# Adding the probabilities of own and neighbouring keys into one block a head

## The chip, the cores and the metric

The kernel runs on one core of one Trainium2 chip. The metric is device time in microseconds (us) of one execution. Before the change the median of 3 runs is 890.19 us (889.38 to 891.42). Five engines work beside each other: PE (TensorE, matmuls; PEld are its weight loads), DVE (VectorE), ACT (ScalarE), POOL (GpSimd) and SP (SyncE, which only issues DMAs here). PE writes to PSUM; DVE and ACT read it.

## The reference

Three layers one behind the other: attention with a window and a few sink keys, a dense layer with a softmax-like gate and a layer norm, and a mixture of experts with one expert per token. The change is in the first alone:

```python
# q, k, v: (4, 8, 768, 64): batch, heads, sequence, head size; n_sink 4, window 128
scores = scale * np.matmul(q, k.transpose(0, 1, 3, 2))
is_sink = pos[None, :] < int(n_sink)
rel = pos[:, None] - pos[None, :]
in_window = (rel >= 0) & (rel < int(window))
scores = np.where(is_sink | in_window, scores, -1000000000.0)
a = np.exp(scores - np.max(scores, axis=-1, keepdims=True))
a = a / (np.sum(a, axis=-1, keepdims=True) + 1e-09)
out = np.matmul(a, v)
# then _moe_ref: h = x @ w_in; solu = h * softmax(h); layer norm; @ w_out
# then _moe2_ref: gate, expert_idx = argmax, relu(x @ w1[e]) @ w2[e] * gate
```

A query at place i of its tile of 128 sees the own tile's keys 0 to i and the previous tile's keys i+1 to 127. So for each query the two sets of places do not overlap.

## The kernel before

The kernel has two stages. The second (from about 525 us of the span) loops over the experts, and nothing in it is touched. The first works through 24 tiles of 128 tokens (4 batches of 6 tiles, `NQ` = 6), written as a software pipeline by hand: every engine has a function `iteration(t, ...)` which lists its instructions in the order in which they run, and semaphores join the engines. An iteration t does the attention of tile a = t+1, the first dense matmul of tile t (`m1`, 24 matmuls of 512 columns), and the second of tile t-1 (`m2`, 48 of 260 columns). In line numbers of the profile:

- `qk` (L1216, L1217): for each of 8 heads, scores against 260 keys: 128 of the previous tile, 4 sinks, 128 of the own tile. For a batch's first tile the previous keys are masked away; for tile 0 they are zeros.
- `mask_scores` (L857, DVE) adds the mask, with the row's maximum; `exps` (L605, ACT) takes exp and the sum; `invert` (L866, L874, DVE) gives 1/sum; `normalise` (L450, POOL) multiplies 260 columns a head by it.
- `flip` (L1226, L1227, PE): two transposes of 128x128 a head (previous and own block), in four groups of two heads. Each group fills the PSUM bank `PT`, which `move_pt` (L613, ACT) copies to SBUF as `pts`; the next group waits for that copy (`pt_out`).
- `pv` (L1241, L1243, PE): previous values by previous probabilities plus own values by own probabilities, into `OT`. Each of these f32 matmuls shows as two instructions. `vt` is double-buffered: the last and this tile's values. `sinks` (L1257) adds the sink keys' part.
- `solu` (L908 to L921, DVE) and `norm_solu` (L467, L469, L473, POOL) are the dense layer's gate and norm; `flip_solu` (L1318) transposes the result into `HB`, `move_lT` (L655, ACT) and `lT_lower` (L925, DVE) split it into a high and a low part. The next `m1` writes `HB` again and so waits for `lT_lower(t, 0)`, and for `move_x` (L636, ACT).
- `split_q_low` (L976, DVE) and `split_low` (L444, POOL) make the low parts of the queries and keys of coming tiles. SP loads keys, queries and values in a fixed order; the values of a tile are loaded as soon as the `pv` that used the same buffer last is done (`weighted`).

On DVE the order around the change is: `solu` with `invert(3)` inside, `weigh`, `split_q_low`, `lT_lower(t, 0)`, `x_low`. On POOL: four `normalise`, `copy_sinks`, `norm_solu`, `send_row`, `split_low`.

## Time and profile before

| | |
|---|---|
| median of 3 runs | 890.19 us (889.38 to 891.42) |
| the profiled execution | 890.03 us, of which the traced span is 888.3 us |
| PE busy in the span | 833.9 us (94%), granted clock 0.975 on average |
| DVE, ACT, POOL busy | 458.8, 465.8, 371.7 us |
| the steady tiles, for instance 205.73 to 224.67 us | 18.94 us a tile |

The page's chain of work that ended last lies to 80% on PE. In the stretch from 60 to 465 us, 21 tiles go by in the steady rhythm and the granted clock is 1.00. A busy PE alone says little, since matmul ends are modelled; what tells is that PE hardly waits for anyone there.

### The profile page before, as it was taken

The numbers are of one execution on the slowest core, as the hardware profiler recorded it, in microseconds if no ns is written. First come the engines' busy times: TensorE is split into PE (matmuls) and PEld (weight loads), VectorE is DVE, ScalarE is ACT, GpSimd is POOL, SyncE is SP. The second block draws the span as 40 slices with busy tenths as digits, with TensorE's granted clock in tenths as the row PEclk, the third lists the DMA queues.
The fourth block names the chain that finished last, engine by engine and source line by source line (L and its number), as shares of the span: only waits on it lengthen the run. The fifth ranks groups of instructions, "written<-read, shape, count | busy, mean of one in ns | idle before, by whom it ended". The sixth has DMA issues, their size and how long they took to land.

```text
span 888.3 us, 17276 instructions
## 1 busy us (share of the span) xinstructions
PE 833.9 (94%) x5349; PEld 710.8 (80%) x5350; DVE 458.8 (52%) x1553; ACT 465.8 (52%) x1063; POOL 371.7 (42%) x498
## 2 busy tenths in 40 slices
PE   3899999999999999999997479999999999999995
PEld 2679888999888999888996458888888888887884
DVE  4776677776677776776776541232321412345220
ACT  5665666665666665666654243342432633556221
POOL 5875655556655556555543403030040400307100
PEclk9899999999999999999999679999999999999998
DMA  9742343332334223433105294161251711634110
GB/s 277 208 110 62 81 112 94 86 73 73 89 98 113 74 73 73 106 88 82 26 24 202 72 339 169 40 223 47 70 195 36 233 36 42 224 111 139 47 38 21
DMA packets 39022, 95.63 MB, mean 108 GB/s; under 512 B 5677, under 2 KB 7725, under 8 KB 38960
## 3 DMA queue, kind: packets, MB, share of 16 engines
q1 hardware_dynamic: 30624, 74.62, 30.0%
q0 software_dynamic: 4160, 12.61, 3.6%
q10 hardware_dynamic: 4176, 7.63, 3.1%
q8 instruction: 31, 0.51, 0.3%
q14 instruction: 31, 0.25, 0.1%
HBM read 80.14 MB, written 15.76 MB: 108 GB/s over the span
## 4 chain that ended last, share of the span: by engine, by line
PE 80%; DVE 5%; ACT 5%; issue 3%; POOL 2%; DMA 2%; SPq 1%; ACTq 1%; POOLq 0%; DVEq 0%
PE XB L1303 15%; PE HB L1431 14%; PE HB L1277 14%; PE bank L1453 12%; PE bank L1457 6%; PE bank L1241 3%; PE bank L1441 3%; PE bank L1226 2%; PE bank L1243 2%; PE bank L1227 2%; DVE LTl L925 2%; PE HB L1318 2%; PE bank L1216 2%; PE bank L1217 2%; ACT LTh L655 2%
## 5 line engine op out<-in xcount | busy, mean ns | idle before, releaser
L450 POOL TENSOR_SCALAR prob<-prob,rinv 128x260 f32<-128x260 f32 x192 | 91.2, 487 | 173.9 <-DVE rinv L874 173.9
L562 POOL DMA_INDIRECT out<-yr,ids x28 | 28.3, 1011 | 225.6 <-issue 225.3
L605 ACT ACTIVATE prob<-prob,nmax 128x260 f32<-128x260 f32 x192 | 96.8, 507 | 42.8 <-DVE nmax L857 41.0
L1187 DVE TENSOR_TENSOR hTl<-bank,hTh 128x512 fp32r<-128x512 f32 x56 | 38.0, 689 | 152.8 <-ACT hTh L821 149.8
L539 POOL TENSOR_TENSOR WL<-est,WH 128x1024 fp32r<-128x1024 f32 x24 | 58.5, 2465 | 71.1 <-ACT WH L685 71.0
L816 ACT ACTIVATE hbuf<-HB 128x512 f32<-128x512 f32 x56 | 33.4, 596 | 85.1 <-PE HB L1431 85.1
L613 ACT COPY pts<-bank 128x512 f32<-128x512 f32 x96 | 55.9, 582 | 41.7 <-PE bank L1227 41.4
L857 DVE CUSTOM_DVE_ANT_0 prob<-bank,mask 128x260 f32<-128x260 f32 x192 | 74.6, 425 | 4.2 <-PE bank L1217 3.0
L1019 DVE TENSOR_TENSOR WL<-est,WH 128x1024 fp32r<-128x1024 f32 x40 | 50.2, 1287 | 51.4 <-ACT WH L685 51.2
L925 DVE TENSOR_TENSOR LTl<-HB,LTh 128x512 fp32r<-128x512 f32 x48 | 33.1, 689 | 84.3 <-ACT LTh L655 84.3
L685 ACT CAST WH<-est 128x1024 fp32r<-128x1024 f32 x64 | 63.2, 1046 | 21.6 <-issue 12.7
L834 ACT ACTIVATE yr<-bank,gates 128x512 f32 x28 | 19.3, 689 | 103.7 <-PE bank L1457 103.7
L1216 PE MATMUL bank<-KH,qs 128*128 128x260 f32 x192 | 57.9, 322 | 10.7 <-DVE qs L976 10.5
L1453 PE MATMUL bank<-WH,hTh 128*128 128x512 f32 x224 | 64.2, 409 | 0.0
L1431 PE MATMUL HB<-WH,x2h 128*128 128x512 f32 x224 | 62.3, 400 | 1.6 <-DVE x2l L1170 1.6
L1431 PE MATMUL HB<-WL,x2h 128*128 128x512 f32 x224 | 62.2, 400 | 0.0
L1453 PE MATMUL bank<-WL,hTh 128*128 128x512 f32 x224 | 62.0, 399 | 0.0
L1431 PE MATMUL HB<-WH,x2l 128*128 128x512 f32 x224 | 61.7, 397 | 0.0
L444 POOL TENSOR_TENSOR KL<-kraw,KH 128x1056 fp32r<-128x1056 f32 x24 | 59.2, 2466 | 4.7 <-ACT KH L592 4.1
L1303 PE MATMUL XB<-WOL,LTh 128*128 128x260 f32 x384 | 60.2, 291 | 0.0
L1303 PE MATMUL XB<-WOH,LTl 128*128 128x260 f32 x384 | 60.2, 290 | 0.0
L1277 PE MATMUL HB<-WIH,xTh 128*128 128x512 f32 x192 | 54.0, 403 | 4.3 <-DVE LTl L925 4.1
(169 smaller groups left out, 2085.2 us busy)
## 6 DMA issues: line engine op xcount, KB each, us to landing
est<-w SPq DMA_DIRECT2D x64, 512.0 KB, 5.0
kraw<-kT SPq DMA_DIRECT2D x48, 264.0 KB, 4.3
qraw<-qT SPq DMA_DIRECT2D x48, 256.0 KB, 5.0
xs<-routed ACTq DMA_DIRECT2D x29, 257.0 KB, 2.7
vt<-v SPq DMA_DIRECT2D x24, 256.0 KB, 3.1
routed<-padrow SPq DMA_DIRECT2D x8, 257.0 KB, 3.4
wst<-w_in SPq DMA_DIRECT2D x4, 512.0 KB, 6.8
wso<-w_out SPq DMA_DIRECT2D x4, 512.0 KB, 6.7
```

The source lines that it names most:

```text
L444: pool.tensor_tensor(KL[:, :, cols], kraw[par][:, :, :], KH[:, :, cols], ALU.subtract).then_inc(k_low, 1)
L450: pool.tensor_scalar(prob[:, h, :], prob[:, h, :], rinv[:, h:h + 1], 1.0, ALU.mult, ALU.mult).then_inc(normed, 1)
L539: pool.tensor_tensor(WL[par][:, c, :], est[c][:, :], WH[par][:, c, :], ALU.subtract).then_inc(ew_lowp, 1)
L605: act.activation(prob[:, h, :], prob[:, h, :], ACT.Exp, bias=nmax[:, h:h + 1], scale=-1.0, accum_out=esum[:, h, 0:1]).then_inc(exped, 1)
L613: act.copy(pts[:, p, :], PT[:, :]).then_inc(pt_out, 1)
L685: act.copy(WH[par][:, c, :], est[c][:, :]).then_inc(ew_high, 1)
L857: dve.tensor_tensor_reduce(out=prob[:, h, :], in0=S[h % 2][:, 0:WIN], in1=mask[:, min(i, NMASK - 1), :], scale=-SCALE, scalar=3e38, op0=AL ...
L1216: pe.matmul(S[h % 2][:, 0:WIN], qs[par][:, h, :], KH[:, h, window_of(i)], start=True, stop=False)
L1277: op = pe.matmul(HB[:, n * DM:n * DM + DM], x[:, P * c:P * c + P], w[:, c, n * DM:n * DM + DM], start=(k, c) == ("hh", 0), stop=(k, c) == ...
L1303: op = pe.matmul(XB[:, n, 0:XH], x[:, P * c:P * c + P], w[:, c, n * XH:n * XH + XH], start=(k, c) == ("hh", 0), stop=(k, c) == ("lh", FC - 1))
L1431: op = pe.matmul(HB[:, n * DM:n * DM + DM], x[:, P * c:P * c + P], w[par][:, c, n * DM:n * DM + DM], start=(k, c) == ("hh", 0), stop=(k, c ...
L1453: pe.matmul(OT[:, :], hTh[:, P * f:P * f + P], w[:, DC + f // 2, (f % 2) * DM:(f % 2) * DM + DM], start=(j == 0 and k == "hh" and c == 0), ...
```

## The change

For each pair of heads POOL now adds the previous tile's block of probabilities onto the own tile's block (`merged`), before it normalises 132 instead of 260 columns a head. So there is one block a head to transpose: `flip` goes from 16 to 8 transposes a tile, in two groups of four heads. With the merged block M, the own values Vo and the previous Vp, the output is Vo·M plus (Vp − Vo)·M where only keys above the query's place count. So three things are added: `v_differ` (POOL) replaces the previous tile's values by Vp − Vo; `keep_prev` (DVE) multiplies the transposed block from PSUM by a 0/1 matrix `below` into a second block of `pts`; ACT's `move_pt` copies the whole block, twice a tile instead of four times. `pv` still has two matmuls a head.

For a batch's first tile (`lone`, tiles 0, 6, 12 and 18) nothing of a neighbour is computed: 132 columns of scores, mask and exp, no merge, no `v_differ`, no `keep_prev`, and one matmul a head in `pv`. The zeros ahead of the first keys go (`KCOL` is 128 smaller, and three memsets of DVE at the start with it).

`split_q_low` gets a wait for the end of `norm_solu`.

```diff
             def normalise(a, p):
 
+                pool.wait_ge(exped, H * a + 2 * p + 2)
+                both = slice(2 * p, 2 * p + 2)
+                if not lone(a):
+                    pool.tensor_tensor(prob[:, both, P + NS:WIN], prob[:, both, P + NS:WIN], prob[:, both, 0:P], ALU.add).then_inc(merged, 1)
+                    pool.wait_ge(merged, HP * paired(a) + p + 1)
                 pool.wait_ge(inverse, HP * a + p + 1)
                 for h in (2 * p, 2 * p + 1):
-                    pool.tensor_scalar(prob[:, h, :], prob[:, h, :], rinv[:, h:h + 1], 1.0, ALU.mult, ALU.mult).then_inc(normed, 1)
+                    pool.tensor_scalar(prob[:, h, P:WIN], prob[:, h, P:WIN], rinv[:, h:h + 1], 1.0, ALU.mult, ALU.mult).then_inc(normed, 1)
+
+            def v_differ(a, par):
+
+                pool.wait_ge(v_in[par], 16 * (a // 2 + 1))
+                pool.wait_ge(weighted, HP * a)
+                pool.tensor_tensor(vt[1 - par][:, :], vt[1 - par][:, :], vt[par][:, :], ALU.subtract).then_inc(v_step, 1)
...
+            def keep_prev(a, p):
+
+                if a == 1:
+                    dve.wait_ge(below_made, 2)
+                dve.wait_ge(pt_out, 2 * a + p + 1)
+                heads = lambda x: x.rearrange("k (h q) -> k h q", h=4)
+                dve.tensor_tensor(heads(pts[:, 2 * p + 1, :]), heads(PT[:, :]),
+                                  below[:, None, :].to_broadcast([P, 4, P]), ALU.mult).then_inc(pt_prev, 1)
...
             def flip(a, p):
 
-                if HP * a + p > 0:
-                    pe.wait_ge(pt_out, HP * a + p)
-                for j in range(2):
-                    h = 2 * p + j
+                if lone(a if p else a - 1) and 2 * a + p > 0:
+                    pe.wait_ge(pt_out, 2 * a + p)
+                elif 2 * a + p > 0:
+                    pe.wait_ge(pt_prev, 2 * paired(a) + p)
+                for j in range(4):
+                    h = 4 * p + j
                     pe.wait_ge(normed, H * a + h + 1)
-                    pe.transpose(PT[:, 2 * j * P:2 * j * P + P], prob[:, h, 0:P], ident[:, :])
-                    op = pe.transpose(PT[:, (2 * j + 1) * P:(2 * j + 2) * P], prob[:, h, P + NS:WIN], ident[:, :])
+                    op = pe.transpose(PT[:, j * P:j * P + P], prob[:, h, P + NS:WIN], ident[:, :])
                 op.then_inc(transposed, 1)
...
                 if att and i is not None:
+                    if moe:
+
+                        dve.wait_ge(lnp_step, LNP_STEPS * t + 4)
                     split_q_low(t + 2, par)
```

PE, within one steady tile, from the two last matmuls of `m1` on: `bank<-ident,prob` are the transposes, `bank<-KH,qs` and `bank<-KL,qs` the scores, `XB<-WO..` is `m2`. Before:

```order
L1312 MATMUL XB<-onehot,tri 128x8 [waits lg_step]
L1313 MATMUL XB<-seen,ones 128x8
L1226 MATMUL bank<-ident,prob 128x128 [waits normed,pt_out]
L1227 MATMUL bank<-ident,prob 128x128
L1226 MATMUL bank<-ident,prob 128x128 [waits normed]
L1227 MATMUL bank<-ident,prob 128x128
L1216 MATMUL bank<-KH,qs 128x260 [waits masked]
L1217 MATMUL bank<-KL,qs 128x260
```

The same place now:

```order
L1366 MATMUL XB<-onehot,tri 128x8 [waits lg_step]
L1367 MATMUL XB<-seen,ones 128x8
L1273 MATMUL bank<-ident,prob 128x128 [waits normed,pt_prev]
L1273 MATMUL bank<-ident,prob 128x128 [waits normed] x3
L1261 MATMUL bank<-KH,qs 128x260 [waits masked]
L1262 MATMUL bank<-KL,qs 128x260
```

Four transposes stand there as before, but they are those of heads 0 to 3, one each; the group of heads 0 and 1 that stood ahead of the third pair's scores is gone, and so is the one inside `m2` after 18 of its matmuls. What the bank waits for is now DVE's `keep_prev` (`pt_prev`) instead of ACT's copy.

DVE, the end of a steady tile: `lnst` and `ubuf` belong to the gate and the norm, `qs` is `split_q_low`, `LTl` is `lT_lower`. Before:

```order
L866 TENSOR_REDUCE rden<-esum 128x2 [waits exped]
L874 RECIPROCAL rinv<-rden 128x2 [waits normed,inv_step]
L914 BN_STATS lnst<-ubuf 128x6 [waits ln_step]
L916 BN_STATS lnst<-ubuf 128x6 [waits ln_step]
L917 TENSOR_SCALAR lnst<-lnst 128x1
L919 BN_AGGR lnst<-lnst 128x2 [waits ln_step]
L921 TENSOR_TENSOR lnst<-lnst 128x1 [waits ln_step]
L953 TENSOR_SCALAR lgst<-lgst 128x1 [waits gate_exp]
L955 COPY xrow<-tokid 128x1 [waits lg_step]
L956 RECIPROCAL xrow<-lgst 128x1
L976 TENSOR_TENSOR qs<-qraw,qs 64x1024 [waits q_high]
L925 TENSOR_TENSOR LTl<-HB,LTh 128x512 [waits lT_high]
```

Now, from the reciprocal on:

```order
L906 RECIPROCAL rinv<-rden 128x2 [waits normed,inv_step]
L914 TENSOR_TENSOR pts<-bank,below 128x512 [waits pt_out]
L957 BN_STATS lnst<-ubuf 128x6 [waits ln_step]
L959 BN_STATS lnst<-ubuf 128x6 [waits ln_step]
L960 TENSOR_SCALAR lnst<-lnst 128x1
L962 BN_AGGR lnst<-lnst 128x2 [waits ln_step]
L964 TENSOR_TENSOR lnst<-lnst 128x1 [waits ln_step]
L996 TENSOR_SCALAR lgst<-lgst 128x1 [waits gate_exp]
L998 COPY xrow<-tokid 128x1 [waits lg_step]
L999 RECIPROCAL xrow<-lgst 128x1
L914 TENSOR_TENSOR pts<-bank,below 128x512 [waits pt_out]
L1019 TENSOR_TENSOR qs<-qraw,qs 64x1024 [waits q_high,lnp_step]
```

One `keep_prev` stands ahead of the statistics, the other ahead of `split_q_low`, and `split_q_low` now also waits for `lnp_step`, which POOL raises at the end of `norm_solu`.

POOL, the head of a steady tile: `vt` is `v_differ`, `prob<-prob` the merge. Before:

```order
L444 TENSOR_TENSOR KL<-kraw,KH 128x8x132 [waits k_high]
L450 TENSOR_SCALAR prob<-prob,rinv 128x260 [waits inverse]
L450 TENSOR_SCALAR prob<-prob,rinv 128x260
L450 TENSOR_SCALAR prob<-prob,rinv 128x260 [waits inverse]
L450 TENSOR_SCALAR prob<-prob,rinv 128x260
```

The same place now:

```order
L467 TENSOR_TENSOR KL<-kraw,KH 128x8x132 [waits k_high]
L484 TENSOR_TENSOR vt<-vt 128x512 [waits weighted,v_in1]
L474 TENSOR_TENSOR prob<-prob 128x2x128 [waits exped]
L478 TENSOR_SCALAR prob<-prob,rinv 128x132 [waits inverse,merged]
L478 TENSOR_SCALAR prob<-prob,rinv 128x132
L474 TENSOR_TENSOR prob<-prob 128x2x128 [waits exped]
L478 TENSOR_SCALAR prob<-prob,rinv 128x132 [waits inverse,merged]
```

Each pair's normalising is led by one addition of 2x128 columns, and the tile by one subtraction of 512.

## Rows read from the trace of the kernel before

**Rows 1.** The page, part 1: engine, busy us (share), instructions.

```profile
PE 833.9 (94%) x5349; PEld 710.8 (80%) x5350; DVE 458.8 (52%) x1553; ACT 465.8 (52%) x1063; POOL 371.7 (42%) x498
```

**Rows 2.** Who waited for whom from 60 to 465 us: in total, times, longest.

```profile
PE HB L1277 <- DVE LTl L925: 3.3, 21, 0.2
PE bank L1226 <- POOL prob L450: 0.6, 1, 0.6
```

**Rows 3.** The chain that ended last, 205 to 226 us: start, us, what.

```profile
205.73 2.99 PE HB L1277 x12
208.71 0.12 PE bank L1216
...
210.56 0.11 PE bank L1226
...
220.64 0.38 PE bank L1241 x4
...
222.59 0.60 PE HB L1318 x4
...
223.22 0.60 ACT LTh L655
...
223.84 0.70 DVE LTl L925
...
224.67 1.38 PE HB L1277 x5
```

**Rows 4.** Groups of instructions of PE: busy us, mean ns, idle before.

```profile
L1226 PE MATMUL bank<-ident,prob 128*128 128x128 f32 x192 | 50.0, 285 | 5.2 <-POOL prob L450 3.8 <-ACT pts L613 1.2
L1241 PE MATMUL bank<-pts,vt 128*64 128x128 f32 x384 | 43.3, 288 | 0.0
```

**Rows 5.** PE in order of time, 200 to 222 us: start, us, instruction.

```profile
203.99 0.65 PE L1257 MATMUL bank<-sinkpT,vs 128*128 128x128 f32 x4
204.47 0.62 PE L1318 MATMUL HB<-ident,ubuf 128*128 128x128 f32 x4
...
212.78 0.31 PE L1226 MATMUL bank<-ident,prob 128*128 128x128 f32 x1
```

**Rows 6.** POOL in order of time, 205 to 226 us.

```profile
211.42 0.95 POOL L450 TENSOR_SCALAR prob<-prob,rinv 128x260 f32<-128x260 f32 x2 [2.32 <-DVE rinv L874]
...
218.40 0.25 POOL L461 TENSOR_TENSOR sinkp<-prob,sinkp 128x32 f32<-128x32 f32 x1
218.61 0.57 POOL L467 TENSOR_TENSOR pw<-lnst,half 128x1 f32<-128x1 f32 x1
219.28 0.95 POOL L469 TENSOR_SCALAR pw<-lnst,pw 128x1 f32<-128x1 f32 x1
220.33 1.52 POOL L473 TENSOR_SCALAR ubuf<-ubuf,pw 128x512 f32<-128x512 f32 x2
...
223.18 2.47 POOL L444 TENSOR_TENSOR KL<-kraw,KH 128x1056 fp32r<-128x1056 f32 x1
```

**Rows 7.** DVE in order of time, 205 to 226 us.

```profile
218.36 0.16 DVE L921 TENSOR_TENSOR lnst<-lnst 128x1 f32<-128x1 f32 x1
...
218.87 1.22 DVE L976 TENSOR_TENSOR qs<-qraw,qs 64x1024 fp32r<-64x1024 f32 x1
```

**Rows 8.** ACT in order of time, 205 to 226 us.

```profile
210.75 0.19 ACT L605 ACTIVATION_READ_ACCUMULATOR prob<-prob,nmax 128x1 f32 x1
```

**Rows 9.** POOL in order of time, 0 to 66 us (the first tiles).

```profile
21.82 1.40 POOL L459 CAST sinkp<-prob 128x32 fp32r<-128x32 f32 x2
...
48.19 0.27 POOL L469 TENSOR_SCALAR pw<-lnst,pw 128x1 f32<-128x1 f32 x1
...
50.40 4.76 POOL L486 TENSOR_TENSOR WOL<-wso,WOH 128x1024 fp32r<-128x1024 f32 x2
55.15 0.93 POOL L450 TENSOR_SCALAR prob<-prob,rinv 128x260 f32<-128x260 f32 x2
```

**Rows 10.** PE in order of time, 60 to 82 us.

```profile
60.42 0.30 PE L1226 MATMUL bank<-ident,prob 128*128 128x128 f32 x1 [0.60 <-POOL prob L450]
```

**Rows 11.** The tile `vt`: its loads, from issue to landing.

```profile
DMA to landing us min/median/max: 2.6/3.1/5.1
```

More of the change, by code:

```diff
@@ L94, in pipeline_kernel @@
         mask = sb(one, "mask", [P, NMASK, WIN], BF16)
+        below = sb(one, "below", [P, P], BF16)
         attn_end = nc.sbuf_base
@@ L251, in masks_made, with lone, paired @@
         def masks_made(i):
-            return 4 + 4 * (i + 1) + min(i + 1, 2)
+            return 4 + sum((4, 5, 4)[:i + 1])
+        def lone(a):
+            return a % NQ == 0
+        def paired(a):
+            return a - -(-a // NQ)
         SINK_STEPS = 3
@@ L266, in window_of, with scored @@
         def window_of(i):
-            return bass.ds(i * STEP, WIN)
+            return bass.ds(i * STEP - P, WIN) if i > 0 else bass.ds(0, STEP)
+        def scored(a):
+            return slice(P if lone(a) else 0, WIN)
         @block.sync
@@ L421, in make_routing, with make_below @@
+            def make_below():
+                pool.memset(below[:, :], 1.0).then_inc(below_made, 1)
+                pool.wait_ge(below_made, 1)
+                pool.affine_select(out=below[:, :], in_=below[:, :], compare_op=ALU.is_gt, fill=0.0,
+                                   base=0, pattern=[[-1, P]], channel_multiplier=1).then_inc(below_made, 1)
             def make_routing():
@@ L493, in iteration @@
                 if att:
+                    if not lone(t + 1):
+                        v_differ(t + 1, 1 - par)
                     normalise(t + 1, 0)
@@ L709, in iteration @@
                 if att:
+                    exps(t + 1, 2)
                     move_pt(t + 1, 0)
-                    exps(t + 1, 2)
                     if i == 1:
@@ L728, in iteration @@
                     exps(t + 1, 3)
-                    if first:
-                        move_pt(t + 1, 2)
                     if i is not None:
@@ L736, in iteration @@
                         split_k_high(t + 3, 1 - par, ahead)
-                    if not first:
-                        move_pt(t + 1, 2)
+                    move_pt(t + 1, 1)
                     if second:
                         out_high(2)
-                    move_pt(t + 1, 3)
                     move_sinks(t + 1)
@@ L912, in solu @@
                     invert(t + 1, 3)
+                    if not lone(t + 1):
+                        keep_prev(t + 1, 0)
                 dve.wait_ge(ln_step, at + 1)
@@ L1068, in iteration @@
                     weigh(t - 2, par)
+                if att and not lone(t + 1):
+                    keep_prev(t + 1, 1)
                 if last:
@@ L1240, in pv @@
                     dst = OT[D * j:D * j + D, P * p:P * p + P]
-                    pe.matmul(dst, vt[1 - par][:, h * D:h * D + D], pts[:, p, 2 * j * P:2 * j * P + P],
-                              start=(p == 0), stop=False, skip_group_check=True)
-                    op = pe.matmul(dst, vt[par][:, h * D:h * D + D], pts[:, p, (2 * j + 1) * P:(2 * j + 2) * P],
-                                   start=False, stop=False, skip_group_check=True)
+                    cols = slice((h % 4) * P, (h % 4) * P + P)
+                    if not lone(a):
+                        pe.matmul(dst, vt[1 - par][:, h * D:h * D + D], pts[:, 2 * (p // 2) + 1, cols],
+                                  start=(p == 0), stop=False, skip_group_check=True)
+                    op = pe.matmul(dst, vt[par][:, h * D:h * D + D], pts[:, 2 * (p // 2), cols],
+                                   start=(p == 0 and lone(a)), stop=False, skip_group_check=True)
                 op.then_inc(weighted, 1)
```

87 lines of the change are left out of this document (43 added, 44 removed).

## The prediction

> **What bounds the kernel now.** I read the page's busy shares first: PE 94%, the others at half that [rows 1]. A busy PE need not be the bound, so next come the waits in the steady stretch from 60 to 465 us. The reader should see how little is there: in 21 tiles PE waits 3.3 us for `lT_lower` at the head of a tile, some 0.16 us each time, and once 0.6 us for POOL's probabilities [rows 2]. Then the chain that ended last, over one tile: from the start of `m1` at 205.73 us to the next at 224.67 it never leaves PE but for one short piece at the end, transposes of the gated tile, ACT's copy (0.60), DVE's subtraction (0.70) [rows 3]. So the steady tile of 18.94 us is PE's own instruction stream. Taking instructions from it shortens the tile one for one until another chain becomes longest. The second stage is not touched; it begins when the last attention tile is done, so a shift of the first stage should pass on whole.
>
> **PE's savings.** A transpose takes 0.11 us on the chain [rows 3]; its 285 ns in the groups is latency, not spacing [rows 4]. Eight of sixteen go: 0.88 us a tile, 0.87 by unrounded starts; I take 0.87. For a lone tile eight of sixteen `pv` matmuls go as well. The `pv` part runs from 220.64 to 222.59 [rows 3], with some 0.17 for its start, for 32 records (384 of L1241 over 24 tiles is 16 a tile, and as many of L1243 [rows 4]): 0.055 a record, sixteen records fewer, 0.88 us.
>
> The scores of a lone tile have 132 columns instead of 260 of an f32r matmul that takes 0.12 [rows 3]. The nearest row of that size is `sinks`, f32r with 128 columns: four start at 203.99 and the next work at 204.47, 0.12 each [rows 5]. So I take no gain. Bounds: by columns it would be 0.06 for each of 16 matmuls in three steady lone tiles, 2.9 us less; on the other side nothing beyond the 0.12 seen.
>
> The Trainium skill ("TensorE: Matmul & The Clock Gate", section "Back-to-back issue gap") gives about 81 ns a matmul for a sustained stream with 128 columns. By that the eight transposes would be worth 0.65 us a tile, and 21 tiles 4.6 us less than by the row; the row measures 0.11 here, and the sum goes by it.
>
> **What is added on POOL.** An addition of 2x128 columns with two inputs is not in the trace. Two-input rows: 32 columns 0.25 us, 1056 columns 2.47 us [rows 6], so 2.17 ns a column, and 0.74 us for 256; bounds 0.54 (no fixed part) and 1.2 (if the strided pair of blocks runs at half rate). `v_differ`, 512 columns, by the same line 1.29 us. Normalising goes from 0.475 us (0.95 for two [rows 6]) to 0.33 at 132 columns, by the slope to the 0.76 of 512 columns. Per tile: 4 x 0.74 + 1.29 − 8 x 0.145 = +3.1 us, on an engine that is busy 42% of the span [rows 1]. What counts is whether it comes late anywhere.
>
> The Trainium skill ("GPSIMD Engine Reference", section "Engine selection") advises VectorE for elementwise adds, GpSimd being about 2x slower with two inputs. The rows agree on the rate (1024 extra columns cost 2.22 us), and DVE would need less than half; the rule would decide only if POOL were late.
>
> *Heads 2 and 3 at the first group.* Their exp ends at 210.94 [rows 8] and does not move. Before, the reciprocals let POOL go at 211.42 and end at 212.37, PE taking them at 212.78 [rows 5, 6]. Now: merge 211.02 to 211.76, normalise 211.85 to 212.5. PE arrives 0.44 earlier, at 212.34, but with heads 0 to 2 first; the fourth transpose is due at 212.67. A fit with 0.1 to spare. At the end of `m2` the last group has about 0.4.
>
> *`v_differ`.* The values land 3.1 us after issue [rows 11], issued when `pv` ends, some 2 us ahead of `m1`: landed about 1.1 us into the tile, differed by 2.4, merge and normalise of pair 0 by 3.9. PE wants it at 6.6. Hidden, unless a load takes over 5.5 us.
>
> **What is added on DVE, and the moved wait.** `keep_prev` reads PSUM like `lT_lower`, 0.70 us [rows 3], 0.60 when pipelined. The first stands in front of the norm's statistics, so the statistics, at 218.52 before [rows 7], end at 218.52 − 0.44 (scores and `m1` are earlier by the dropped first group) + 0.60 = 218.68. Then POOL: the power 0.57, then L469. That one took 0.95 here and 0.27 in the second tile [rows 6, 9]; here it runs from 219.28 to 220.23, and DVE's `split_q_low`, with two SBUF inputs, from 218.87 to 220.09 [rows 7]. POOL seems to be held until DVE's instruction ends. The new wait takes the two apart, so I take 0.27: both halves of `ubuf` (1.52) are done at 221.32, where before they were at 221.85. The power and gaps are as in rows 6. Bound: if it stays at 0.95, 222.0.
>
> Behind that wait DVE has `split_q_low` (1.22, done at 222.62) and behind it `lT_lower`. PE reaches the gated tile's transposes at 222.59 − 0.87 = 221.72 [rows 3], needs the first half of `ubuf` (220.57): 1.1 us to spare. ACT's copy ends at 223.82 − 0.87, about 222.95 [rows 3], so DVE is free 0.33 us before it is needed, and the next `m1` starts at 223.80 instead of 224.67. The queries' low part is also wanted, by the next tile's first scores, at about 222.95; 0.3 to spare again. For a lone tile everything on POOL and DVE is lighter and PE is 0.88 earlier: about even. So all of 0.87 arrives, with margins of 0.1 to 0.3 us at three places; I charge 0.05 us a tile for them. The second `keep_prev` and the query load behind the later `split_q_low` meet idle time.
>
> **The first tiles.** Up to about 60 us POOL and ACT bound. In iteration −1 shorter masks, exps and one ACT copy less ahead of the last exps bring the sinks' copy (21.82 [rows 9]) about 2.0 us forward. Then it is given back: POOL works without a gap, with the weights' low parts up to 55.15 [rows 9], and the merges add 0.57 for each of three pairs. `scale_out(3)`, `take_wprime` and `lT_lower` now stand behind a `split_q_low` that waits, so the second `m1` starts some 1.3 us later than before. `v_differ` and the merges before the group that waited 0.60 at 60.42 [rows 10] leave it about 0.7 late. With the group of that tile that goes (0.43) and no further wait, the stretch up to 73 us ends at about +0.1. Bounds −3 (the early gain stays) and +3 (POOL's merges at their upper bound).
>
> **Sum.** 21 steady tiles x 0.87 = 18.3. Three lone tiles in them x 0.88 = 2.6. Small waits −21 x 0.05 = −1.1. First tiles −0.1. Together 19.7 us off the profiled execution's own 890.03 us: 870.3. Its 890.03 lies 0.16 under the median of the runs, which is nothing here. Forecast 870 us.
>
> **Rivals.**
> (B) *A margin is missing in each tile.* If the merge takes 1.0 instead of 0.74, heads 2 and 3 are late by 0.15; if L469 stays at 0.95, `split_q_low` ends at 223.3 and the next `m1` starts 0.35 late. Either gives back 0.15 to 0.5 us a tile: 0.3 x 21 = 6.3, 876.5 us. For it: the margins are thin. Against: they are worked out on the conservative side.
> (C) *The new wait makes DVE and POOL the longest chain; slower than before.* m1 of the next tile comes at the end of `norm_solu` + 0.08 + 1.22 + 0.70 + 0.14. Each slip beyond 0.33 us is paid 21 times. It loses the gain at a slip of 1.3 us; merges at 1.2 us and a POOL held by other DVE work could bring 1.4: 870 + 21 x 1.07 = 892.5 us. Against: POOL stood idle for 2.32 us ahead of a pair [rows 6], and a merge fits in there.
> (D) *More.* The lone tiles' scores gain by columns and the first tiles keep their 2 us: 865.5 us. Against: `sinks` [rows 5].
> (E) *The gain is eaten exactly,* 890 us: nothing speaks for it.
> The Trainium skill ("GPSIMD Engine Reference", section "Specifications") says that the engine's SBUF interfaces are shared with VectorE, with contention from instructions with two SBUF inputs; rows 6, 7 and 9 agree (0.95 against 0.27 us).
>
> **Chances.** Forecast 0.58, B 0.25, C 0.06, D 0.08, E 0.03. The range holds the forecast with its bounds and nearly all of B and D: 864.5 to 880. About 0.2% (1.8 us) is what a measurement tells from no change here; faster by more than that 0.91, within it 0.03, slower 0.06.
>
> **What would show it.** Steady tiles of 18.1 us and lone ones of 17.2; PE's waits in the steady stretch still under 0.4 us a tile; L469 at 0.27; the merge at 0.74 and `v_differ` at 1.3; the second `m1` at about 53.4 us; the second stage's length unchanged. The forecast is wrong if PE waits at its first group of transposes for POOL, or at the head of `m1` for `lT_lower` longer than 0.16, with `split_q_low` just before.

## The result and the profile after

The changed kernel takes 881.9 us (881.33 to 884.03, 4 runs), beside 890.81 us (889.38 to 891.56, 4 runs) of the kernel before on the same chip: a ratio of 0.9908, 95% interval 0.9893 to 0.9924. It is faster, by 8.9 us. The forecast was 20 us, and the time lies above the range of 864.5 to 880. The profiled execution has a span of 879.7 us at a mean granted clock of 0.977, where before it was 888.3 at 0.975; so the clock over the whole span is no part of the answer.

Where it went is read from the starts of `m1`, one a tile (t = 0 to 23), in the PE timelines of both kernels:

| | before | after | change | forecast |
|---|---|---|---|---|
| `m1` of t = 1 | 52.11 | 56.61 | +4.5 | +1.3 |
| `m1` of t = 2 | 72.88 | 79.53 | +6.65 | +0.1 |
| from there to `m1` of t = 23 | 398.51 | 383.87 | −14.64 | −19.8 |
| from there to the end of the span | 416.91 | 416.30 | −0.6 | 0 |
| span | 888.3 | 879.7 | −8.6 | −19.7 |

So there are two misses: 6.5 us in the first tiles and 5.2 us in the 21 tiles that follow. Most steady tiles came to 18.43 us instead of 18.07 (those behind a lone tile to 18.24, and the first two and the last of them to 18.07 to 18.11); the three lone ones to 17.76, 17.98 and 17.74. The last difference of the table says little: from `m1` of t = 23 to the end of the span the thirteen traces of this case have 415.1 to 418.1 us.

The changed kernel's page, part 1 (engine, busy us, share, instructions):

```profile
PE 819.0 (93%) x5093; PEld 689.3 (78%) x5094; DVE 489.8 (56%) x1590; ACT 439.2 (50%) x1015; POOL 439.4 (50%) x599
```

Against [rows 1] POOL has 68 us more, DVE 31 more, PE 15 less. The waits of PE from 60 to 465 us (in total, times, longest):

```profile
PE HB L1331 <- DVE LTl L968: 3.6, 18, 0.6
PE bank L1261 <- issue: 2.6, 4, 1.7
```

This view looks as harmless as [rows 2]. The steady loss isn't in it, because it lies under the records of the transposes before it, which overlap; it is in the chain of waits. The changed kernel's chain, one steady tile (start, us, what):

```profile
207.16 3.00 PE HB L1331 x12
...
213.92 0.49 PE bank L1273 x3
...
214.44 0.33 PE bank L1273
...
219.57 0.43 PE bank L1273 x4
```

Four transposes cost 0.43 us in the second group (219.57) and 0.84 in the first: the fourth, which needs the normalised block of head 3, starts late. That is the first margin of the prediction ("a fit with 0.1 to spare"). POOL in the same tile (start, us, instruction, idle before):

```profile
209.23 1.31 POOL L484 TENSOR_TENSOR vt<-vt 128x512 f32<-128x512 f32 x1
210.48 0.75 POOL L474 TENSOR_TENSOR prob<-prob 128x256 f32<-128x256 f32 x1
...
212.82 0.74 POOL L474 TENSOR_TENSOR prob<-prob 128x256 f32<-128x256 f32 x1 [0.76 <-ACT prob L642]
213.66 0.73 POOL L478 TENSOR_SCALAR prob<-prob,rinv 128x132 f32<-128x132 f32 x2
...
221.08 0.27 POOL L503 TENSOR_SCALAR pw<-lnst,pw 128x1 f32<-128x1 f32 x1
...
223.14 2.06 POOL L514 DMA_INDIRECT routed<-xrow,posu  x1 [0.17 <-issue]
```

POOL waited 0.76 us for ACT ahead of the merge of heads 2 and 3, so it isn't POOL's load that makes it late: ACT's exps are late, and they are late from DVE. DVE in the same tile:

```profile
210.65 0.61 DVE L990 TENSOR_SCALAR onehot<-iota,lgst 128x8 bf16<-128x8 f32 x1
211.18 0.41 DVE L889 CUSTOM_DVE_ANT_0 prob<-bank,mask 128x260 f32<-128x260 f32 x1
...
216.20 0.16 DVE L1013 TENSOR_TENSOR seen<-seen,onehot 128x8 bf16<-128x8 bf16 x1
...
223.00 1.22 DVE L1019 TENSOR_TENSOR qs<-qraw,qs 64x1024 fp32r<-64x1024 f32 x1 [1.65 <-POOL ubuf L507]
```

`onehot` is 8 columns wide and took 0.61 us. It ends at 211.26, with POOL's merge (211.23). The mask of head 2 stands right behind it, 4.02 us after `m1`. In the kernel before, both are quicker (DVE in order of time, 209 us and 48 us):

```profile
209.21 0.23 DVE L947 TENSOR_SCALAR onehot<-iota,lgst 128x8 bf16<-128x8 f32 x1
209.36 0.43 DVE L857 CUSTOM_DVE_ANT_0 prob<-bank,mask 128x260 f32<-128x260 f32 x1
...
48.30 0.89 DVE L994 TENSOR_SCALAR wso<-wso,gcol 128x512 f32<-128x512 f32 x2 [0.86 <-DMA wso<-w_out]
```

There that mask is 3.63 us after `m1` (205.73), 0.39 less. The changed kernel's own tiles show that it is this one instruction. `onehot` starts 3.49 us after `m1` in each steady one. From t = 2 and t = 3 no merge runs when it starts, it takes 0.23 us, and the tiles are the 18.09 and 18.07 us of the forecast. From t = 4, 6, 7 and 8 it takes 0.79, 0.42, 0.63 and 0.60 us, and the tiles are 18.61, 18.24, 18.44 and 18.42. In all 18 steady tiles, what `onehot` takes beyond 0.23 us the tile takes beyond 18.1, to within 0.06 us. POOL of the kernel before, in the same tile:

```profile
208.15 0.94 POOL L450 TENSOR_SCALAR prob<-prob,rinv 128x260 f32<-128x260 f32 x2 [1.44 <-DVE rinv L874]
...
222.02 1.12 POOL L480 DMA_INDIRECT routed<-xrow,posu  x1 [0.17 <-issue]
```

POOL was done at 209.09, just ahead of `onehot`. And `send_row`, 1.12 us there, took 2.06 in the changed kernel (223.14): it ran beside `split_q_low`, which the added wait had put there.

The first tiles show the same pattern, larger. DVE of the changed kernel:

```profile
48.07 1.32 DVE L1037 TENSOR_SCALAR wso<-wso,gcol 128x512 f32<-128x512 f32 x2
50.06 1.22 DVE L1019 TENSOR_TENSOR qs<-qraw,qs 64x1024 fp32r<-64x1024 f32 x1 [0.67 <-POOL ubuf L507]
51.31 2.87 DVE L1037 TENSOR_SCALAR wso<-wso,gcol 128x512 f32<-128x512 f32 x2
...
55.78 0.69 DVE L968 TENSOR_TENSOR LTl<-HB,LTh 128x512 fp32r<-128x512 f32 x1 [0.29 <-ACT LTh L692]
```

and POOL and PE beside it:

```profile
48.06 1.96 POOL L507 TENSOR_SCALAR ubuf<-ubuf,pw 128x512 f32<-128x512 f32 x2
50.55 2.96 POOL L520 TENSOR_TENSOR WOL<-wso,WOH 128x1024 fp32r<-128x1024 f32 x1 [0.52 <-ACT WOH L716]
```

```profile
56.61 1.74 PE L1331 MATMUL HB<-WIH,xTh 128*128 128x512 f32 x4 [2.27 <-DVE LTl L968]
58.15 1.91 PE L1331 MATMUL HB<-WIL,xTh 128*128 128x512 f32 x4
```

`scale_out(3)` took 2.87 us instead of 0.89, beside POOL's subtraction for `WOL`. ACT's `WOH`, `LTh`, DVE's `LTl` and the second `m1` follow it. PE had then waited 2.27 us, and ran at a lower granted clock: 1.9 us for four matmuls that take 1.0 at full clock. The windows of the changed kernel (window, us, busy of PE, PEld, DVE, ACT, POOL, granted clock, DMA share, GB/s):

```profile
56.00:66.00 10.00, 9.07 (x42) 7.07 (x42) 6.55 (x29) 3.88 (x11) 7.75 (x8) 0.83 0.24 60
```

Before, the same window has 1.00. The mean of 0.83 is a stretch at 1.2 GHz (57.0 to 60.4 us) within 2.4.

### The profile page after: what moved, and what is told of

The parts are those of the page before. It is cut to its first block, busy times and chain, and to the rows that moved or that the text cites. A ratio compares the mean times of both kernels' runs of the same rounds, so it can differ in the third digit from the quotient of the medians.

```text
span 879.7 us, 16899 instructions
## 1 busy us (share of the span) xinstructions
PE 819.0 (93%) x5093; PEld 689.3 (78%) x5094; DVE 489.8 (56%) x1590; ACT 439.2 (50%) x1015; POOL 439.4 (50%) x599
## 4 chain that ended last, share of the span: by engine, by line
PE 78%; DVE 6%; ACT 4%; issue 4%; POOL 3%; DMA 2%; SPq 1%; ACTq 1%; POOLq 0%; DVEq 0%
PE XB L1357 15%; PE HB L1478 15%; PE HB L1331 14%; PE bank L1500 12%; PE bank L1504 6%; PE bank L1273 3%; PE bank L1488 3%; PE bank L1295 2%; PE bank L1297 2%; PE bank L1261 2%; PE bank L1262 2%; PE HB L1372 2%; DVE LTl L968 2%; ACT LTh L692 1%; ACT WH L722 1%
## 5 line engine op out<-in xcount | busy, mean ns | idle before, releaser
L599 POOL DMA_INDIRECT out<-yr,ids x28 | 28.3, 1010 | 225.6 <-issue 225.3
L642 ACT ACTIVATE prob<-prob,nmax 128x260 f32<-128x260 f32 (+1 forms) x192 | 93.4, 489 | 65.5 <-DVE nmax L889 65.5
L478 POOL TENSOR_SCALAR prob<-prob,rinv 128x132 f32<-128x132 f32 x192 | 70.0, 377 | 36.6 <-DVE rinv L906 28.7
L474 POOL TENSOR_TENSOR prob<-prob 128x256 f32<-128x256 f32 x80 | 59.1, 739 | 51.0 <-ACT prob L642 50.6
L889 DVE CUSTOM_DVE_ANT_0 prob<-bank,mask 128x260 f32<-128x260 f32 (+1 forms) x192 | 70.0, 401 | 6.9 <-PE bank L1262 4.0
L1261 PE MATMUL bank<-KH,qs 128*128 128x260 f32 (+1 forms) x192 | 55.8, 311 | 14.0 <-POOL mask L415 10.5
L1019 DVE TENSOR_TENSOR qs<-qraw,qs 64x1024 fp32r<-64x1024 f32 x24 | 31.6, 1318 | 46.3 <-POOL ubuf L507 38.0
L1504 PE MATMUL bank<-WH,hTl 128*128 128x512 f32 x224 | 56.9, 396 | 0.5 <-DVE hTl L1232 0.5
```

Of the source, the lines that this page charges most:

```text
L474: pool.tensor_tensor(prob[:, both, P + NS:WIN], prob[:, both, P + NS:WIN], prob[:, both, 0:P], ALU.add).then_inc(merged, 1)
L478: pool.tensor_scalar(prob[:, h, P:WIN], prob[:, h, P:WIN], rinv[:, h:h + 1], 1.0, ALU.mult, ALU.mult).then_inc(normed, 1)
L642: act.activation(prob[:, h, scored(a)], prob[:, h, scored(a)], ACT.Exp, bias=nmax[:, h:h + 1], scale=-1.0, accum_out=esum[:, h, 0:1]).then ...
L889: dve.tensor_tensor_reduce(out=prob[:, h, scored(a)], in0=S[h % 2][:, scored(a)], in1=mask[:, min(i, NMASK - 1), scored(a)], scale=-SCALE, ...
L1261: pe.matmul(S[h % 2][:, scored(a)], qs[par][:, h, :], KH[:, h, window_of(i)], start=True, stop=False)
L1504: op = pe.matmul(OT[:, :], hTl[:, P * f:P * f + P], WH[par][:, DC + f // 2, (f % 2) * DM:(f % 2) * DM + DM], start=False, stop=(f == FC - 1))
```

## The experiments

All times are medians beside the kernel before on the same chip, which had 889.87 us in the first set, 890.76 in the second and 888.65 in the third; ratios carry their 95% interval, and kernels of different sets are compared by them. "t=2" is the start of that tile's `m1` in the profiled execution (before 72.88, changed kernel 79.53), "stretch" the 21 tiles from there (before 398.51, changed 383.87).

### First set: which part costs what

**The added wait taken away.** Everything else as in the changed kernel.

```
-                    if moe:
-
-                        dve.wait_ge(lnp_step, LNP_STEPS * t + 4)
                     split_q_low(t + 2, par)
```

> The changed kernel without the added wait of split_q_low, in every tile. Theory A (the wait puts split_q_low beside POOL's send_row, which is held, 2.06 us in place of 1.12; POOL then starts the next tile late, so the merge of heads 0 and 1 collides with DVE's onehot, which is held until the merge ends, and heads 2 and 3 are late at the first transposes): send_row back to 1.1, L503 up to 0.95, POOL some 0.3 us earlier in the tile, onehot 0.3 instead of 0.61, a steady tile about 18.2 instead of 18.43 (5 us over 21 tiles); the second m1, which stands behind that wait in the first tiles, at 53 instead of 56.6 us (3.5 us). Together about 873.5 us. Theory B (the merge and the normalising are in themselves longer than PE's slack, whatever POOL does before): the steady tile stays at 18.43, only the first tiles gain: 878 us.

Measured 881.11 us (880.65 to 881.72), ratio 0.9902 (0.9886 to 0.9919); t=2 at 77.46, stretch 384.70. POOL in this kernel:

```profile
219.85 2.55 POOL L507 TENSOR_SCALAR ubuf<-ubuf,pw 128x512 f32<-128x512 f32 x2
222.57 1.10 POOL L514 DMA_INDIRECT routed<-xrow,posu  x1 [0.17 <-issue]
```

`send_row` is back at 1.10, but `split_q_low` (219.78, 1.22 us) now holds `ubuf`, 2.55 instead of 1.52. The hold has moved, not gone, and POOL is free for the next tile at the same time. The expectation of 873.5 us missed: `onehot` still takes 0.69 us, and the steady tiles 18.48 to 18.53. So in the steady tile the wait by itself is neither the fault nor a gain. The 2.1 us that t=2 gains don't show in the time; 0.8 are given back in the stretch and 0.9 behind it, which is within what traces differ by there.

**The wait taken away in the second tile alone.**

```
-                    if moe:
+                    if moe and not second:
```

> The changed kernel without the added wait in the second iteration only (t = 0). Theory A: there the wait holds, in DVE's order, scale_out(3), take_wprime and lower(t, 0); the second m1 comes at about 53 instead of 56.6 us and is then at full clock (another 1.6 us): about 877.5 us, steady tiles as in the changed kernel. Rival: POOL's additions in its gapless second iteration are what costs the first tiles, and the wait only lies beside it: no change, 881.9 us.

Measured 882.72 us (881.51 to 884.18), ratio 0.9917 (0.99 to 0.9933), t=1 at 56.51: no change, as the rival had it. `scale_out(3)` still stands behind `keep_prev(1)` and `split_q_low` and still takes 2.88 us. Taking the wait alone doesn't take the instruction out of `WOL`'s reach.

**`v_differ` behind the third normalise.**

```
-                    if not lone(t + 1):
-                        v_differ(t + 1, 1 - par)
                     normalise(t + 1, 0)
...
                         normalise(t + 1, 2)
+                        if not lone(t + 1):
+                            v_differ(t + 1, 1 - par)
```

> The changed kernel with v_differ moved on POOL from ahead of the first merge to behind the third pair, where POOL stands idle for 1.5 us. Theory A (collision of the first merge with onehot): the merge ends 1.3 us earlier, ahead of onehot, which takes 0.23 again; heads 2 and 3 are 0.38 us earlier, the wait at the first transposes falls from 0.4 to about 0.05, the steady tile from 18.43 to 18.1: 6 us less, about 876 us. Theory B (merge plus normalising too long by themselves): the steady tile stays at 18.43, 881.9 us.

Measured 889.51 us (886.48 to 893.3), ratio 0.9997 (0.998 to 1.0014): the whole gain lost. `onehot` is down to 0.35, but 5.5 us later `v_differ` meets another short instruction of DVE, and steady tiles are 18.73 us, 0.3 more than in the changed kernel. DVE and POOL of this kernel:

```profile
214.90 0.35 DVE L990 TENSOR_SCALAR onehot<-iota,lgst 128x8 bf16<-128x8 f32 x1
...
220.41 1.17 DVE L1013 TENSOR_TENSOR seen<-seen,onehot 128x8 bf16<-128x8 bf16 x1
```

```profile
220.26 1.29 POOL L484 TENSOR_TENSOR vt<-vt 128x512 f32<-128x512 f32 x1
```

`seen`, 0.16 us in the changed kernel, took 1.17, and ended with `v_differ`. Behind it stand the gate and the reciprocals of the last pair, and PE now waits at the second group of transposes:

```profile
PE bank L1273 <- DVE pts L914: 4.7, 16, 0.4
```

The expectation missed, but the miss shows the mechanism twice over: a long instruction of POOL with two SBUF inputs holds even 8 columns of DVE until it ends, and it matters which DVE instruction it meets.

**The lone part alone**, built on the kernel before: no scores, exps, transposes and `pv` of a neighbour for a sequence's first tile, no merging.

```
-                    pe.matmul(S[h % 2][:, 0:WIN], qs[par][:, h, :], KH[:, h, window_of(i)], start=True, stop=False)
+                    pe.matmul(S[h % 2][:, scored(a)], qs[par][:, h, :], KH[:, h, window_of(i)], start=True, stop=False)
...
+                    if not lone(a):
+                        pe.transpose(PT[:, 2 * j * P:2 * j * P + P], prob[:, h, 0:P], ident[:, :])
```

> The kernel before with only the second half of the change: nothing of a neighbour is computed for a batch's first tile (scores, mask, exp and normalising on 132 columns, one transpose and one pv matmul a head), no merging and no added wait. By PE's rows: 8 transposes 0.87, 8 matmuls 0.88, scores 0.3 less: 2.0 us for each of three steady lone tiles, 6 us, and 2 to 3 us at tile 0, since no merges eat them again: about 881.5 us, as much as the whole change. Rival (the lone tiles are bound by other engines): under 3 us, 887 or more.

Measured 883.68 us (882.94 to 885.96), ratio 0.9928 (0.9911 to 0.9944). Steady tiles stay at 18.94; each lone one falls from 19.13 to 17.95, −1.2 against the forecast's −1.75; t=2 is at 71.57, 1.3 earlier than before. That is 6.2 us, and it leaves 2.7 of the whole change's 8.9 for the merging, which has 18 steady tiles to gain on. By the ratios it is 1.8 us, and their intervals overlap. So most of what the changed kernel gained can be had without any merging.

A lone tile falls short here although `split_q_low` has no added wait. The chain that ended last in this kernel's lone tile (start, us, what) shows PE waiting for the gated tile:

```profile
143.34 0.77 POOL ubuf L481
...
144.16 0.67 PE HB L1331 x4
```

PE needs less time in a lone tile, and then POOL's `norm_solu`, behind DVE's statistics, is the later one.

### Second set: `v_differ` and the two scale_outs moved

**`v_differ` behind the first normalise**, and **behind the second**. The edit is as above with another place.

> The changed kernel with v_differ moved on POOL behind the normalising of heads 0 and 1. The last runs left theory A in this form: a DVE instruction that uses the second SBUF interface waits for POOL's two-input instruction to end; the first merge held onehot (0.61 in place of 0.23 us), and in the run with v_differ behind the third pair v_differ held seen (1.17 in place of 0.16). Here the first merge starts at about 2.6 us into the tile and ends ahead of onehot (3.5), v_differ runs from 4.2 to 5.5 beside DVE work that reads PSUM, but delays the second merge by some 0.1 us. Expected: onehot 0.25 to 0.35, seen 0.16, steady tile 18.15 to 18.2 (from 18.43), about 877.5 us. Theory B (merge and normalising too long in themselves): 18.4, 881.9 us.

> The same with v_differ behind the normalising of heads 2 and 3: it delays nothing ahead of the first transposes; the third merge is 0.8 us later and touches seen (up to 0.4 us held), which the second group of transposes has room for. Theory A: steady tile 18.05 to 18.1, 21 tiles x 0.35 = 6 to 7 us less, about 875.5 us. Theory B: 18.4, 881.9 us.

Measured 879.2 us (877.14 to 879.92), ratio 0.9869 (0.9852 to 0.9886), and 877.79 us (874.68 to 879.39), ratio 0.9853 (0.9827 to 0.988). Both have steady tiles of 18.05 to 18.13 us, as the theory of the one collision expected and its rival (18.4) did not. DVE, POOL and PE of the second:

```profile
208.87 0.24 DVE L990 TENSOR_SCALAR onehot<-iota,lgst 128x8 bf16<-128x8 f32 x1
```

```profile
210.68 0.74 POOL L474 TENSOR_TENSOR prob<-prob 128x256 f32<-128x256 f32 x1 [1.39 <-ACT prob L642]
...
212.20 1.28 POOL L484 TENSOR_TENSOR vt<-vt 128x512 f32<-128x512 f32 x1
```

```profile
212.00 0.64 PE L1273 MATMUL bank<-ident,prob 128*128 128x128 f32 x4
212.39 0.37 PE L1261 MATMUL bank<-KH,qs 128*128 128x260 f32 x1
```

`onehot` is at 0.24, the four transposes take 0.39 us from their start to the next work (213.78 to 214.52, 0.74, in the changed kernel), and `v_differ` stands where DVE reads `HB` from PSUM (0.69 us as ever). `send_row` is still held there (2.07 us), and it costs nothing. The stretch is 378.95 us, 19.56 less than before; the forecast's terms for it make 19.8. In part that agreement is luck: the three lone tiles give 4.0 us instead of 5.2, and the 1.1 us that were charged for small waits hardly came. What the steady tiles lacked was this one hold, 0.35 us a tile where it falls.

In the first of the two kernels one tile shows the same again. From t=2 (79.38) `onehot` met `v_differ`, which starts 0.05 us after it in the trace, took 1.37 us, and the tile 19.19.

**Both scale_outs ahead of the waiting `split_q_low`**, `v_differ` as in the changed kernel.

```
+                if second:
+                    scale_out(2)
                 if att and not lone(t + 1):
                     keep_prev(t + 1, 1)
...
-                    scale_out(2)
+                    scale_out(3)
                 if att and i is not None:
```

> The changed kernel, in the second iteration alone with DVE's scale_out(2) ahead of the second keep_prev and scale_out(3) ahead of split_q_low and its wait. Theory: in the first tiles keep_prev, which waits for ACT's copy behind late transposes, stands ahead of scale_out(2) on DVE, so scale_out(3) slides under POOL's WOL subtraction and takes 2.87 us in place of 0.89; the second m1 waits for all that (56.6 against 52.1 us before), PE idles 2.3 us and its next 12 matmuls run at half clock. Expected: scale_out(3) under 1.2 us, the second m1 at 53 to 54 us and at full clock, 877 us. Rival: POOL's own added work is what delays it; then 56 us and 881.5.

Measured 880.75 us (880.21 to 883.14), ratio 0.9896 (0.9877 to 0.9915); t=1 at 56.69, so nothing in the place it was made for. `scale_out(3)` took 1.32 us ahead of them, and `split_q_low` took its place beside POOL's two subtractions. DVE and POOL of this kernel:

```profile
51.01 3.38 DVE L1019 TENSOR_TENSOR qs<-qraw,qs 64x1024 fp32r<-64x1024 f32 x1 [0.67 <-POOL ubuf L507]
```

```profile
50.95 5.69 POOL L520 TENSOR_TENSOR WOL<-wso,WOH 128x1024 fp32r<-128x1024 f32 x2
```

1.22 us of work took 3.38. Whichever of the two stands behind the wait for `ubuf` arrives just as `WOL` begins and is held, `split_q_low`, which reads two tensors from SBUF, and `scale_out`, which reads one.

**Both moves together.**

> Both: v_differ behind the second pair, and the reordered second iteration. If the two losses are apart, as theory A has it, their gains add: steady tile 18.1, second m1 at 53.5 us, about 871 us. If one hides the other: 875 us or more.

Measured 876.86 us (876.6 to 877.13), ratio 0.9846 (0.983 to 0.9863); t=1 at 57.07 instead of the 53.5 expected. The reordering adds nothing that can be told from `v_differ` alone (0.9853).

### Third set: the first tiles

**`split_q_low` without the wait, ahead of `keep_prev(1)`, in the second tile alone**, as the kernel before has it. Built on the kernel with both moves.

```
                 if second:
                     scale_out(2)
+                    split_q_low(t + 2, par)
...
-                if att and i is not None:
+                if att and i is not None and not second:
```

> Built on the kernel with v_differ behind the second normalise and both scale_outs ahead of the waiting split_q_low. There split_q_low itself took 3.38 us (1.22 alone), beside POOL's two WOL subtractions. Here, in the second tile alone, split_q_low stands without the added wait between scale_out(2) and keep_prev(1), as in the kernel before. Theory H (the second m1 is late because the added wait and keep_prev push an SBUF instruction of DVE behind ubuf, into POOL's low parts of w_out): split_q_low takes 1.2 near 47, scale_out(3) ends by 50.5, nothing of DVE is left for WOL to hold, lT_lower follows ACT's copy at about 54, the second m1 starts near 54.5 instead of 57.1, and the kernel takes 874.3 us. Rival W (POOL's added merges and v_differ make ubuf late, and that alone sets the second m1): the second m1 stays at 56.5 to 57, 876.9 us.

Measured 875.65 us (875.3 to 876.76), ratio 0.9853 (0.9837 to 0.987); t=1 at 55.79, t=2 at 77.36. DVE and PE of this kernel:

```profile
47.51 1.27 DVE L1019 TENSOR_TENSOR qs<-qraw,qs 64x1024 fp32r<-64x1024 f32 x1
...
49.59 0.90 DVE L1037 TENSOR_SCALAR wso<-wso,gcol 128x512 f32<-128x512 f32 x2
...
54.95 0.69 DVE L968 TENSOR_TENSOR LTl<-HB,LTh 128x512 fp32r<-128x512 f32 x1 [2.48 <-ACT LTh L692]
```

```profile
55.79 1.17 PE L1332 MATMUL HB<-WIH,xTh 128*128 128x512 f32 x4 [0.16 <-DVE LTl L968]
```

The long holds are gone: 1.27 and 0.90 us, DVE idle for 2.48 ahead of `LTl`, PE waiting 0.16 and at full clock. (Short ones are left: `scale_out(2)` takes 1.55 us instead of 0.88 beside a merge.) Yet `m1` is only 1.3 us earlier than with both moves, half of what was expected. The holds were part of it: beside the changed kernel, t=2 is 2.2 us earlier. Something else sets the rest.

**The additions of the first two paired tiles made small.** First on the changed kernel, then on the kernel just told. Both leave out most of the merging of these two tiles; a small addition still takes 0.20 us.

```
-                    pool.tensor_tensor(prob[:, both, P + NS:WIN], prob[:, both, P + NS:WIN], prob[:, both, 0:P], ALU.add).then_inc(merged, 1)
+                    w = 4 if a <= 2 else P
+                    pool.tensor_tensor(prob[:, both, P + NS:P + NS + w], prob[:, both, P + NS:P + NS + w], prob[:, both, 0:w], ALU.add).then_inc(merged, 1)
...
+                w = 8 if a <= 2 else H * D
```

> The changed kernel, in which the merges and v_differ of the first two paired tiles (a = 1 and 2) add only 4 of the 128 columns of a block and 8 of 512 columns; this leaves that part of the computation out. All waits and the order stay. Theory W (POOL's added work): four merges at about 0.25 instead of 0.74 and v_differ at 0.2 instead of 1.3 bring ubuf of the first gated tile 3.0 us forward, the second m1 with it, from 56.6 to 53.6, the third some 3.5 us, and the kernel to 878.3 us. Theory H (holds behind the added wait): POOL is early, but scale_out(3) still stands behind the wait and is held by WOL (over 2 us instead of 0.9), so about half of it arrives: second m1 at 55, 880.3 us. Both can hold at once; the duration of scale_out(3) and the start of ubuf tell them apart.

> The kernel of the first run of this set (split_q_low ahead of keep_prev in the second tile, v_differ late) with the same small additions for a = 1 and 2; it leaves that part of the computation out. If holds and added work make up the loss of the first tiles together: second m1 at 51.5 to 52.5 (before 52.1), third at 72.5 to 73 (before 72.9), 870.5 us, which is the time forecast for the changed kernel. If only the order counts: as the first run of this set, 874.3. If something else costs in the first tiles, the second m1 stays at 54 or later and the time over 873.

The first: 880.2 us (879.14 to 881.79), ratio 0.9896 (0.988 to 0.9913); `ubuf` is 2.0 us earlier, t=1 at 54.62, t=2 at 78.36. `scale_out(3)` is still held, and PE's wait ahead of `m1` has grown to 3.93 us, after which it runs at the lower clock: of the 2.0 us, 1.2 are left at t=2 and 0.1 at t=3. DVE and PE:

```profile
49.32 2.87 DVE L1039 TENSOR_SCALAR wso<-wso,gcol 128x512 f32<-128x512 f32 x2
```

```profile
54.62 2.05 PE L1333 MATMUL HB<-WIH,xTh 128*128 128x512 f32 x4 [3.93 <-DVE LTl L970]
```

The second: 872.81 us (871.39 to 876.07), ratio 0.9827 (0.9801 to 0.9853); t=1 at 52.33, t=2 at 73.29. PE:

```profile
52.33 1.16 PE L1334 MATMUL HB<-WIH,xTh 128*128 128x512 f32 x4 [0.15 <-DVE LTl L970]
```

Without the long holds and with little of the added work, the first tiles are back where they were before the change (52.11 and 72.88). Of the 6.65 us at t=2, 2.2 belong to the order on DVE, the place of `v_differ` and the holds that they bring (79.53 to 77.36), 4.1 to POOL's added merges and `v_differ` (77.36 to 73.29), and 0.4 is left. These sizes come from one traced execution each; the medians of the last two kernels lie 2.8 us apart, not 4.1.

These two causes are not all. The first `m1` of this kernel is at 26.28, 3.6 us ahead of the kernel before (29.87), and nothing of that is left at t=1. Part of it goes in granted clock, in the last eight of the matmuls that work out `w_prime` from the weights (start, us, instruction; the kernel before, then this one):

```profile
45.93 1.89 PE L1327 MATMUL XB<-parked,wg 128*8 128x256 f32 x8
```

```profile
44.56 3.33 PE L1384 MATMUL XB<-parked,wg 128*8 128x256 f32 x8
```

PE had waited 0.92 us for `keep_prev` and 0.74 for POOL's probabilities just ahead, and from 44.9 to 48.3 us the granted clock is 0.50; before, it is 1.00 from 28.3 to 485.7 us. In the kernel without the small additions the same eight take 3.02 us, in the changed kernel 3.55.

The version to keep is the one with `v_differ` behind the second normalise and, in the second tile, both scale_outs and `split_q_low` ahead of `keep_prev` and of `ubuf`: 875.65 us, ratio 0.9853. It beats both kernels. Against the two others of ratios 0.9846 and 0.9853 the intervals overlap; only the traces put it ahead (t=2 at 77.36, against 78.66 and 79.15; `m1` of t=23 at 456.95, against 459.55 and 458.10).

## Why the prediction missed

**What held.** The bound was PE's own stream. A transpose less was worth 0.11 us: with `v_differ` moved, steady tiles are 18.08 us, against the 18.07 that the working gives. The costs on POOL came as worked out from rows of other sizes: the merge 0.739 us (0.74 forecast), `v_differ` 1.28 to 1.31 (1.29), L503 0.27 where it had been 0.95 (0.27). A normalise was a little dearer, 0.36 (0.33). The end of the steady tile, with the moved wait, came out even: in the waits from 60 to 465 us `lT_lower` has 3.6 us, beside 3.3 before. The second stage's length did not change. The rival that made the new wait the longest chain is refuted by the kernel without it (881.11 against 881.9).

**The first group of transposes** (forecast: normalised at 212.5, due at 212.67). This step failed, by the start of the chain and not by its parts. "Their exp ends at 210.94 and does not move" is what was wrong. Counted from `m1`, the second merge was to start at 5.29 us and the block to be normalised at 6.77; they came at 5.66 and 7.23. The working took the exps of heads 2 and 3 as unmoved, since nothing on DVE and ACT ahead of them changes in the program. But the time of DVE's `onehot` depends on what POOL does beside it. Before, POOL had finished pair 0 there; now it merges, with two SBUF inputs, and DVE stands still till that ends. With the masks 0.39 us late, the fit of 0.1 us became a wait of 0.35. The prediction had seen one such hold [rows 6, 7, 9], and used it for the one instruction that it made faster; it didn't ask where else the added instructions, 5 a tile, would bring new ones. The rival "a margin is missing in each tile", 0.3 us each, names this place and its size, through another cause (a merge of 1.0 us), and of that cause nothing was seen.

A second step put POOL's merge of pair 0 there. The prediction had `v_differ` done 2.4 us into the tile and pair 0 normalised by 3.9; by that the merge would have ended ahead of `onehot` (3.49). Measured are 3.38 and 4.90, the merge from 3.32 to 4.07. `send_row` took 2.06 instead of 1.12 us, held by the `split_q_low` that the added wait had moved beside it, and POOL started the tile about 1 us later. Taking the wait away didn't cure this, since then `ubuf` is held for as long; moving `v_differ` from ahead of the merge did, with `send_row` still at 2.07. The prediction listed what stands behind the waiting instruction on DVE, but not what stands behind `norm_solu` on POOL.

**The first tiles** (forecast +0.1, bounds ±3; measured +6.65). The early gain came, even more than forecast: the first `m1` was at 26.36 instead of 29.87. The giving back was undersized in both of its terms. POOL's added work was charged with 0.57 us for each of three pairs, and `v_differ` with nothing ahead of the second `m1`. In the run that takes most of it away it is worth 4.1 at t=2: four merges of 0.73 and one `v_differ` of 1.3 stand ahead of `ubuf` on a POOL with hardly a gap (3.5 us at the second `m1`, 55.79 to 52.33), and the next tile adds the rest. The order on DVE was charged with nothing for `scale_out(3)`, which took 2.87 us for 0.89. And the waits that came of it cost once more, in granted clock, for which the sum had no term: 12 matmuls of `m1` took 4.58 us instead of 2.99, and the eight for `w_prime` 3.55 instead of 1.89.

**The lone tiles** (forecast 17.2; 17.4 from 19.13 less 1.75). Measured 17.74 to 17.98 from 19.13 and 19.16. The scores did gain a little, against the forecast of nothing. The chain of the changed kernel in the lone tile:

```profile
137.30 0.06 PE bank L1261
137.36 0.11 PE bank L1262
...
150.98 0.31 issue
151.29 0.36 PE bank L1261
```

Four matmuls of 132 columns take 0.40 us, of 260 columns 0.48. But at 150.98 PE has nothing to do for 0.31 us and the scores start slowly after it: they wait for the queries' low part, done at 151.19. `lT_lower` stands behind it on DVE, from 151.22 to 151.91, and `m1` follows at 152.06. This was the 0.3 us "to spare" of the prediction, for which it called the lone tile "about even"; for a tile in which PE is 0.88 us earlier and POOL's norm isn't, it wasn't. The moved wait isn't the whole of it: without it a lone tile takes 17.95 us in the kernel with the lone part alone, where PE waits for `ubuf`, and 17.74 to 17.77 in the changed kernel.

**Smaller slips.** The lower bound of the merge (no fixed part) is 0.56 us by its own rate, not 0.54. That DVE "would need less than half" for an addition isn't borne out by the row nearest to it: `split_q_low` takes 1.22 us for 1024 columns, 1.19 ns each against POOL's 2.17. Nothing in the forecast hangs on either.

**The sum.** 19.7 forecast; 5.2 less in the stretch and 6.5 less in the first tiles; the rest of the span gave 0.6: 19.7 − 5.2 − 6.5 + 0.6 = 8.6, the difference of the spans.

The Trainium skill ("SBUF — State Buffer", section "Who interferes with whom") says that a DVE instruction with two SBUF inputs contends with a GpSimd instruction that reads SBUF, and that in a contention whoever comes first has the shared ports for its whole instruction. The runs agree as to the whole instruction: `seen` took 1.17 us instead of 0.16 and ended 0.03 us after `v_differ`; `ubuf` took 2.55 instead of 1.52 and `split_q_low` 3.38 instead of 1.22, about the other's remaining time and then their own. Who comes first can't be read from the starts alone: the `onehot` of 1.37 us started at 82.87, and `v_differ`, which held it, at 82.92. The same section names `tensor_scalar` among the instructions that can enter a 2-port mode and so contend with one SBUF input. The traces agree: `onehot` and `scale_out` are of this kind, and took 0.61 us for 0.23 and 2.87 for 0.89.

## What to carry to other kernels

When an edit adds long instructions with two SBUF inputs to POOL, or moves one on DVE by a wait, lay the two engines' timelines side by side and look at what each new instruction would meet: the short DVE instructions on which masks or norms hang are the ones that hurt, and a margin of 0.1 us is none. Put the added instruction where POOL waits for another engine and DVE works from PSUM; here one move of a line was worth 4.9 us over 21 tiles. In stretches where an engine has no gap, charge every added microsecond of it in full, and ask what the waits that follow may cost once more in granted clock. And price the parts of a change apart: here the lone tiles alone brought 6.2 of 8.9 us, with none of the merging.

## What the runs showed of the hardware

POOL and DVE hold each other in both directions and for the whole instruction. A short one that is held ends 0.03 to 0.04 us after the one that holds it; a long one takes about what is left of the other and then its own time. Held on DVE: `onehot` (8 columns) 0.61 us for 0.23, `seen` (8 columns) 1.17 for 0.16, `scale_out` 2.87 for 0.89, `split_q_low` 3.38 for 1.22. Held on POOL: `ubuf` 2.55 for 1.52, and also the issue of an indirect DMA, 2.06 for 1.12, which computes nothing. POOL's one-input normalise holds `onehot` too, but it lasts only 0.36 us: in the kernel with `v_differ` behind the third normalise, one that started 0.06 us ahead of `onehot` made it 0.33 to 0.36 us. DVE's mask, which reads PSUM and one SBUF tensor, isn't held: 0.43 us at 213.11 in the changed kernel, beside the merge from 212.82 to 213.56. A group of four f32r matmuls went from 0.48 to 0.40 us when its columns were halved, the first alone at 0.06. What stays open is how the early gain of 3.6 us is used up where neither the long holds nor the full additions are there (the clock of the eight matmuls is 1.4 us of it), and why one lone tile in three takes 0.2 us more.
